# Attention, four experts and a rational layer on one core: order of sums, casts, turns and last products

## What was changed

Four reorderings; no operation is added or taken away. (1) VectorE's `take_sums(UNITS - 2)`, the sums of the third group, go ahead of `low(UNITS - 1, f)` of slot 2. (2) `high_pair(1, 0)`, the cast of the first pair of expert 1, moves from slot 5 (behind its transforms) to slot 4 (ahead of them); pairs 1, 2 and 3 are cast behind the C11 quarter of pairs 0, 1 and 2. Before, pair 1 was cast at slot 7, and pairs 2 and 3 at the end of pairs 0 and 1. (3) The turns of tiles 5 to 8 come at slots 4, 6, 8 and 10 of the rational layer in place of 4, 5, 6 and 7, and the second bank for the guess of the reciprocal is used from chunk 12 on in place of chunk 8. (4) In the last chunk but one, all high products come first and need the high part alone; the low products follow behind a wait of their own.

```diff
-X2_SLOT = 4
+X2_SLOTS = {4: 5, 6: 6, FC: 7, FC + 2: 8}
+TWO_Y_BANKS = FC + 4
...
-    return X2_FIRST + f - X2_SLOT if k == START[MOE] and f >= X2_SLOT else None
+    return X2_SLOTS.get(k * FC + f - S0)
...
-    return 1 if c < FC else c % 2
+    return 1 if c < TWO_Y_BANKS else c % 2
...
@@ outer_product(k, f), TensorE
-                if s >= S0:
+                split = k == len(ITER) - 1 and f == FC - 2
+                if split:
+                    pe.wait_ge(hi_rational, s - S0 + 1)
+                elif s >= S0:
                     pe.wait_ge(lo_rational, s - S0 + 1)
...
                     for i, (h, w) in enumerate(((hi, w2_hi), (hi, w2_lo), (lo, w2_hi))):
+                        if split and i == 2:
+                            continue
...
+                if split:
+                    pe.wait_ge(lo_rational, s - S0 + 1)
+                    for t in range(tiles_of(k)):
+                        last = nc.tensor.matmul(sum_bank(k, t), lo[:, t * P:(t + 1) * P], w2_hi[:, f, :],
+                                                start=False, stop=False)
@@ ScalarE
                 high(UNITS - 1, f)
+                if f == 4:
+                    high_pair(1, 0)
...
-                if f in (5, 7):
-                    high_pair(1, (f - 5) // 2)
...
                     high_quarter(k, p, "C11")
                     if is_first(k) and p == 0 and e > 1:
                         high_pair(e, FP - 1)
+                    if k == START[1] and p < FP - 1:
+                        high_pair(1, p + 1)
                     if k == START[1] and p == 0:
                         for c in (0, 1):
                             high_w2(1, c)
...
                     high_quarter(k, p, "C21")
                     high_quarter(k, p, "C12")
-                    if k == START[1] and p < 2:
-                        high_pair(1, p + 2)
                     if k == START[1] and p < 3:
                         for c in (2 * p + 2, 2 * p + 3):
                             high_w2(e, c)
@@ guess(c), ScalarE
-                elif c < FC:
+                elif c < TWO_Y_BANKS:
                     act.wait_ge(g_done, c)
-                elif c == FC:
+                elif c == TWO_Y_BANKS:
                     act.wait_ge(x2_lo, NT)
@@ VectorE
             for f in range(FC):
-                low(UNITS - 1, f)
                 if f == LAG - 1:
                     take_sums(UNITS - 2)
+                low(UNITS - 1, f)
```

## The program it belongs to

```python
# attention: 2 x 8 heads x 576 x 64, a causal band of 32 in heads 0-3, dilated by 4 in heads 4-7
attn = softmax(where(mask, q @ k.T / 8, -1e9)); x = (attn @ v)            # as [1152, 512]
# four experts: every token goes through all of them
for e in range(4):
    out += p[:, e:e+1] * (relu(x @ w1[e]) @ w2[e])                         # 512 -> 1024 -> 512
# rational layer: 512 -> 2048 -> 512
h = out @ w_in
g = (a0 + a1*h + a2*h**2 + a3*h**3) / (1 + |b0|*|h| + |b1|*h**2 + 1e-6)
return g @ w_out
```

## Baseline

| | |
|---|---|
| time of the profiled execution | 655.07 us |
| span in the profile | 653.3 us |
| TensorE (PE) busy | 638.8 us, 98% |
| VectorE (DVE), ScalarE (ACT), GpSimd (POOL) busy | 61%, 51%, 42% |
| load of 256 KB of weights, issue to landing | 2.7 us |
| expert 1, pair 0: first product starts | 149.97 us |
| expert 1, pair 1: first product starts | 163.89 us |
| second-layer products of the last chunk but one start | 645.59 us |

### One profiled run, no edit

One profiled execution on the slowest core, in us unless ns is written; L12 is line 12 of the kernel. 1 busy time (PEld: TensorE's weight loads), 2 busy tenths in 40 slices (PEclk: granted clock), 3 DMA queues, 4 the chain that ended last, 5 costly groups with the idle time before them and its releaser, 6 DMA issues.

```text
span 653.3 us, 10568 instructions
## 1 busy us (share of the span) xinstructions
PE 638.8 (98%) x3904; PEld 569.3 (87%) x3904; DVE 400.1 (61%) x799; ACT 333.1 (51%) x831; POOL 276.8 (42%) x277
## 2 busy tenths in 40 slices
PE   6999999998999999999999999999999999999997
PEld 6888888897998889988989888889899898899996
DVE  7655544772653547324455334447988888889896
ACT  6987563243422244211343211436877787877774
POOL 5794222028850488300587100325722577632221
PEclk9999999998999999999999999999999999999999
DMA  9824200003230113100023100121440000001011
GB/s 319 264 65 135 64 14 1 1 2 95 66 97 1 33 65 107 55 1 1 33 98 98 34 0 1 33 65 49 142 165 0 2 2 0 2 2 49 1 50 48
DMA packets 19612, 36.88 MB, mean 56 GB/s; under 512 B 3240, under 2 KB 4264, under 8 KB 19560
## 3 DMA queue, kind: packets, MB, share of 16 engines
q1 hardware_dynamic: 19560, 36.20, 17.2%
HBM read 33.84 MB, written 2.36 MB: 55 GB/s over the span
## 4 chain that ended last, share of the span: by engine, by line
PE 84%; DVE 6%; ACT 5%; issue 2%; DMA 1%; POOL 1%; POOLq 0%; ACTq 0%
PE ps_o L676 33%; PE ps_h L597 19%; PE ps_h L655 15%; PE ps_q L655 6%; PE ps_a L676 5%; PE ps_b L676 3%; ACT scratch L789 2%; PE ps_a L533 1%; DVE stage L1134 1%; PE ps_o L567 1%; DMA raw<-in_weights 1%; DVE rational L1311 1%; DVE t_lo L1142 1%; ACT scratch L799 0%; PE ps_b L567 0%
## 5 line engine op out<-in xcount | busy, mean ns | idle before, releaser
L676 PE MATMUL ps_o<-w_hi,h_hi 128*128 128x512 f32 x360 | 143.2, 398 | 1.8 <-DVE acc L1117 1.6
L676 PE MATMUL ps_o<-w_hi,h_lo 128*128 128x512 f32 x360 | 142.8, 397 | 0.0
L676 PE MATMUL ps_o<-w_lo,h_hi 128*128 128x512 f32 x360 | 142.4, 395 | 0.0
L1437 POOL TENSOR_TENSOR w_lo<-raw,w_hi 128x512 fp32r<-128x512 f32 x32 | 41.7, 1326 | 162.4 <-ACT w_hi L843 162.4
L597 PE MATMUL ps_h<-x_hi,w_hi 128*128 128x384 f32 (+1 forms) x320 | 104.5, 326 | 0.0
L597 PE MATMUL ps_h<-x_lo,w_hi 128*128 128x384 f32 (+1 forms) x320 | 102.5, 320 | 0.0
L597 PE MATMUL ps_h<-x_hi,w_lo 128*128 128x384 f32 (+1 forms) x320 | 102.2, 319 | 0.0
L1451 POOL TENSOR_TENSOR h_lo<-rational,h_hi 128x384 fp32r<-128x384 f32 x47 | 47.7, 1014 | 108.9 <-ACT h_hi L1027 108.9
L676 PEld LDWEIGHTS ps_o<-w_hi,h_lo 128*128 128x128 f32 x360 | 67.7, 188 | 16.2
L1209 DVE TENSOR_TENSOR stage<-ps_h,stage 128x320 f32<-128x320 f32 (+1 forms) x72 | 32.7, 455 | 79.0 <-PE ps_h L655 70.2
L676 PEld LDWEIGHTS ps_o<-w_hi,h_hi 128*128 128x128 f32 x360 | 67.8, 188 | 13.4 <-DVE h_lo L1107 1.9
(11 more groups left out here) (154 smaller groups left out, 1437.4 us busy)
## 6 DMA issues: line engine op xcount, KB each, us to landing
raw<-in_weights SPq DMA_DIRECT2D x24, 512.0 KB, 4.0
raw<-in_weights SPq DMA_DIRECT2D x32, 256.0 KB, 2.7
raw_last<-in_weights SPq DMA_DIRECT2D x16, 256.0 KB, 6.4
scratch<-in_qk_dil SPq DMA_DIRECT2D x8, 352.0 KB, 4.6
scratch<-in_qk_plain SPq DMA_DIRECT2D x8, 304.0 KB, 4.2
out_t<-acc SPq DMA_DIRECT2D x9, 256.0 KB, 2.1
scratch<-in_v_dil SPq DMA_DIRECT2D x8, 208.0 KB
scratch<-in_v_plain SPq DMA_DIRECT2D x8, 192.0 KB, 3.9
```

The costliest lines, as they stand in the source:

```text
L676: last = nc.tensor.matmul(sum_bank(k, t), h[:, cols], w[:, f, :], start=f == 0 and i == 0, stop=f == FC - 1 and i == 2)
L1437: last = nc.gpsimd.tensor_tensor(w1_lo[:, 2 * p + c].rearrange("p a b -> p (a b)"), raw1[:, c], w1_hi[:, 2 * p + c].rearrange("p a b -> p ...
```

## Forecast, written ahead of the run

TensorE, busy 98% of the span, was taken as the bound. Gains of 6.1 us, less 2.2 (new snapshot wait), 1.3 (clock) and 0.3 (later pair), left about 2.4: 652.8 us predicted, range 650.4 to 654.0.

## On the chip

About level: a run takes 0.18% less time than it did.

| | before | after |
|---|---|---|
| median time | 655.33 us (655.01 to 656.98, 20 runs) | 654.76 us (653.32 to 656.36, 20 runs) |
| ratio | | 0.9982, 95% interval 0.9974 to 0.9990 |
| profiled execution: time, span | 655.07, 653.3 us | 653.76, 651.9 us |

The change makes the kernel 0.18% faster by the ratio of all executions (the medians are 0.57 us apart, 0.09%), where 0.4% was forecast. The times after lie on two levels: 7 of 20 at 653.3 to 653.8 us with a mean granted clock of 1.000, 12 at 654.7 to 655.2 us with 0.996 or 0.997, and one at 656.4 us with 0.994. The profiled execution is of the first level.

What follows compares the result with a forecast made beforehand.

Steps and rivals of the forecast that it cites:

- The step that failed: Expert 1's pairs: GpSimd's times stay, cast of pair 1 at about 152.6, while TensorE comes 5 us earlier.
- The sums' 1.4 us: Third group's sums: VectorE can start at about 126.6, not 128.00; TensorE's 1.6 us wait shrinks by about 1.4.
- The first snapshot's wait and the clock behind it, 3.6 us together: Second expert's casts: pair 1's cast moved behind the snapshot removes its 1.8 us wait and 1.7 us of slow clock.
- The new wait at the second snapshot: Next snapshot, behind chunk 3's cast: TensorE wants it at about 161.5, gets it at 163.7, a 2.2 us wait.
- Clock lost behind the new wait, 1.3 us on average: Behind the new snapshot wait: most of the 1.7 us of clock is lost again, 1.3 in the sum.
- Turns 0.8 and split 0.3: Turns two slots apart win 0.6 us, some 0.8 with the restart; split last low products win 0.2 to 0.3.
- Strongest way to no gain: Casts a slot later: GpSimd's low parts of pair 1 late, second wait and slow stretch, 655.5 us; within 0.2%: 0.11.
- 6.1 us won: TensorE's four gaps: sums, casts with clock, turns and split together win about 6.1 us before losses.

## Looking back

### Why the prediction missed

The forecast was 652.8 us, 2.5 under the kernel before, with 650.4 to 654.0 as the range; measured were 654.76, 0.6 under it. The main cause: the early cast of pair 0 started GpSimd's subtraction beside VectorE's sums and stretched three entries of the timeline from 0.75, 0.42 and 0.42 us to 1.85, 1.40 and 2.07, so that TensorE waited 1.5 us for a low part. With GpSimd alone held back by a wait the kernel took 652.9 us, which is 1.9 of the 2.0 us that the forecast missed by; with pair 0's cast back at its old slot it took 653.0.

- *The step that failed*: "GpSimd's times stay where they are (the cast of pair 1 still comes at about 152.6), while TensorE comes 5 us earlier". Neither held. GpSimd's subtraction of pair 0 moved from 142.94 to 136.19, into VectorE's sums. The wait that followed took back what the third group's sums had won, so pair 0 began at 150.20 us, not earlier than before (149.97). In the new order the cast of pair 1 stands behind the C11 quarter of pair 0, so it follows TensorE: it came at 154.26, and with it GpSimd's subtractions, the load and the next snapshot (ScalarE's copy of ps_h, which TensorE needs before it can go on) came late. With GpSimd held back, cast and snapshot came at 152.53 and 163.68, as forecast.
- *The sums' 1.4 us*: on TensorE right, the wait is gone. On the total it was worth 0.9 alone (654.49 us), as the snapshots, which follow other engines, held TensorE in pairs 0 and 1.
- *The first snapshot's wait and the clock behind it, 3.6 us together*: both disappeared in pair 0 as told, but little of it passed the next snapshot. Behind that one TensorE went on at 166.52 us before, and at 166.01 in the changed kernel, so of the 5 us of sums, wait and clock only 0.5 were left; the forecast left 2.8 there, and with GpSimd held back 2.4 were left (164.15). The clock's 1.7 us were no gain in most executions of the kernel before. With the turns and last products alone, in a profile with full clock, TensorE waited 1.65 us for that snapshot instead and went on at 166.75. Of 47 executions of the kernel before, 25 had full clock and took 655.2 to 655.6 us, against 655.07 for the profiled one with its slow stretch. Only with the casts in an order that also moves the next snapshot were both won (652.51 us without the other parts).
- *The new wait at the second snapshot*: foreseen, with its cause: the snapshot stands behind a cast that waits for a load that waits for GpSimd. It measured 2.7 us, not 2.2, from 163.3 to 166.0 in place of 161.5 to 163.7, all about 2 us late by the failed step. Moving those casts behind the next quarter took 654.76 to 651.44 us.
- *Clock lost behind the new wait, 1.3 us on average*: near. It happened in 13 of 20 executions and costs 1.5 us, the distance of the two levels: 1.0 us on average, and the whole 1.5 on the median. The kernel with GpSimd held back also has both levels (651.5 and 652.9 us), with three of five executions on the upper one, so how near its median comes to 652.8 hangs on how often the clock fell.
- *Turns 0.8 and split 0.3*: near, 1.3 measured with the two alone (654.05 us).
- *Strongest way to no gain*: the case given there, a second wait and 655.5 us, named the low parts of pair 1 as late. A second wait did come, but from VectorE and 20 us earlier.

In terms of the sum: 6.1 us won less 1.5 (low part), 2.7 (snapshot) and 1.5 (clock, in most runs) is 0.4 us, and 0.6 was measured. The casts alone cost 0.4 us at full clock and 1.6 on the median (656.97 us); sums, turns and last products paid for them. With pair 0's cast left at its old slot and the second-layer casts moved behind the next quarter, the same change gives 649.73 us (the kernel with both mends); with one of VectorE's adds in pair 1 also moved ahead of three sums it gives 648.64.

### What to carry to other kernels

An engine that starts earlier because its input comes earlier also runs beside other neighbours: look at what it will now overlap, VectorE and GpSimd above all, before counting its old times as fixed. An instruction that is moved behind another engine's result from then on follows that engine's delays. A wait removed is worth only the distance to the next gate (a point where the engine must wait for a chain of others); write down for each gate when it is wanted and when it is ready, with a slow-clock stretch in between taken out. Where times lie on levels, compare level with level and count how often each occurs: the median can jump from one to the other. On an engine that runs in order, an instruction that may wait for a load should not stand in front of one that TensorE needs.

### What the runs showed of the hardware

GpSimd and VectorE hold each other up when they work side by side. While GpSimd subtracted (136.19 to 141.1), VectorE's 256-column sums of two SBUF operands took up to 2.07 us in place of 0.42, and GpSimd's own pair of subtractions 2.96 us in place of 2.54. Later, in the kernel with both mends, one low part from two SBUF operands took 2.09 us at 155.76, where its like took 0.49 us at 183.32 in the kernel before, with GpSimd idle. VectorE's sums out of PSUM with a scalar took 2.05 us for three at 160.78 in the kernel with both mends, with GpSimd busy nearly all the time, and 1.40 us for two at 128.00 in the kernel before with GpSimd idle, 0.68 and 0.70 us each: no stretch. The Trainium skill, "SBUF — State Buffer", section "Who interferes with whom", says that a VectorE instruction with two SBUF inputs contends with a GpSimd instruction that reads SBUF, since the second input comes through an interface that both share. By that rule, the trace agrees: the instructions with two SBUF inputs are the stretched ones, and the one with a single large input, in PSUM, is not.

The granted clock does not follow from the length of a wait alone. In profiled executions of one kernel each, it fell to 0.5 (1.2 GHz) for some us behind waits of 1.8 us (the kernel before) and 2.4 us (pair 0's cast at slot 5), and stayed at 1.00 behind 1.77 us (turns and last products alone), 2.21 (sums alone), 2.5 (GpSimd held back) and 2.67 us (the changed kernel). Four executions of the kernel without a wait of TensorE behind 40 us (both mends and the add moved ahead) lay within 0.05 us; those are too few to say that its clock never falls.
